# Three PSUM banks in turn for attention's transposed blocks and three for its scores, in place of two and four

## What was changed

Fills go through banks 3, 4 and 5 in turn, scores through banks 0, 1 and 2. A fill now waits for the `low` of the fill three before it, in place of two before. A score tile waits for the `masked` of a tile nearer to it than before; tile 8 still takes two neighbouring banks, and the order of the three banks alternates from pair to pair so that this fits. The order of the work on each engine stays as it was.

```diff
-        PT, PX, PY = (4, 5), 6, 7
+        SCORES, PT, PX, PY = 3, (3, 4, 5), 6, 7
...
+        def score_banks(p, i):
+            if i == NB - 1:
+                return (p % 2, p % 2 + 1)
+            return (((0, 2, 1), (2, 0, 1))[p % 2][i % SCORES],)
+
+        def minimum_ahead(p, i):
+            last = (NB + 1) * p + i + (i == NB - 1) - SCORES
+            return NB * (last // (NB + 1)) + min(last % (NB + 1), NB - 1) + 1 if last >= 0 else 0
...
+        def fill_bank(p, k):
+            return PT[(FILLS * p + k) % len(PT)]
...
             def score(n):
...
-                last = 10 * p + i + (i == NB - 1) - 4
-                if last >= 0:
-                    pe.wait_ge(lowest, NB * (last // 10) + min(last % 10, NB - 1) + 1)
-                bank = (10 * p + i) % 4
+                if minimum_ahead(p, i):
+                    pe.wait_ge(lowest, minimum_ahead(p, i))
+                banks = score_banks(p, i)
...
             def turn(p, k):
...
-                if FILLS * p + k >= 2:
-                    pe.wait_ge(pt_l, FILLS * p + k - 1)
-                if k == 1 and p >= 2:
+                if FILLS * p + k >= len(PT):
+                    pe.wait_ge(pt_l, FILLS * p + k - len(PT) + 1)
+                if k == len(PT) - 1 and p >= 2:
                     pe.wait_ge(r_copied, p - 1)
...
                     if u < EARLY:
-                        pe.wait_ge(lowest, STEPS - 2 + u)
+                        pe.wait_ge(lowest, STEPS - 1 + u)
```

More of the change, by code:

```diff
@@ L375, in stacked, with of_bank @@
             return bass.AP(full.tensor, full.offset, [[full.ap[0][0], P], [ROW, nb], [1, ni * P]])
-        def of_bank(k):
+        def fill_bank(p, k):
+            return PT[(FILLS * p + k) % len(PT)]
+        def of_bank(p, k):
             _, b, nb, i, ni = FILL[k]
-            full = psum[:, PT[k % 2], 0:nb * ni * P]
+            full = psum[:, fill_bank(p, k), 0:nb * ni * P]
             return full if nb == 1 or i < 4 else full.rearrange("p (b c) -> p b c", b=nb)
@@ L857, in high @@
                 rows = D if k == FILLS - 1 else P
-                nc.scalar.copy(stacked(pth, k)[0:rows], of_bank(k)[0:rows]).then_inc(pt_h, 1)
+                nc.scalar.copy(stacked(pth, k)[0:rows], of_bank(p, k)[0:rows]).then_inc(pt_h, 1)
             def copy_early(p):
@@ L1087, in masked @@
                     dve.wait_ge(exped, NB * (p - 1))
-                bank = (10 * p + i) % 4
+                banks = score_banks(p, i)
                 out_at, c_at = pr[:, at_tile(i):at_tile(i) + w], c8[:, p % 2, 0:w]
                 if i < NB - 1:
-                    src = psum[:, bank, 0:w]
+                    src = psum[:, banks[0], 0:w]
                 else:
-                    src = psum[:, bank:bank + 2, 0:w // 2]
+                    src = psum[:, banks[0]:banks[1] + 1, 0:w // 2]
                     out_at = out_at.rearrange("p (a c) -> p a c", a=2)
@@ L1114, in low @@
                     last = stacked(pth, k)
-                    nc.vector.tensor_tensor(last[D:P], of_bank(k)[0:D], last[0:D].bitcast(F32),
+                    nc.vector.tensor_tensor(last[D:P], of_bank(p, k)[0:D], last[0:D].bitcast(F32),
                                             ALU.subtract).then_inc(pt_l, 1)
                 else:
-                    nc.vector.tensor_tensor(stacked(ptl, k), of_bank(k), stacked(pth, k).bitcast(F32),
+                    nc.vector.tensor_tensor(stacked(ptl, k), of_bank(p, k), stacked(pth, k).bitcast(F32),
                                             ALU.subtract).then_inc(pt_l, 1)
@@ L1123, in copy_turned @@
                     dve.wait_ge(r_out[p % 2], 16 * (p // 2))
-                nc.vector.tensor_copy(rturn[:, p % 2, :], psum[0:NB, PT[1], P:2 * P]).then_inc(r_copied, 1)
+                nc.vector.tensor_copy(rturn[:, p % 2, :], psum[0:NB, fill_bank(p + 1, FILLS - 1), P:2 * P]).then_inc(r_copied, 1)
             def copy_late_a(p):
@@ L1411, in mask @@
                 p, i = tile_of(n)
-                bank, w = (10 * p + i) % 4, keys(i)
+                bank, w = score_banks(p, i)[-1], keys(i)
                 if i == NB - 1:
-                    bank, w = bank + 1, w // 2
+                    w = w // 2
                 nc.tensor.matmul(psum[:, bank, w - D:w], ident_b[:], mask_b[:], start=False,
@@ L1425, in score @@
                     pe.wait_ge(q_l, p + 1)
-                last = 10 * p + i + (i == NB - 1) - 4
-                if last >= 0:
-                    pe.wait_ge(lowest, NB * (last // 10) + min(last % 10, NB - 1) + 1)
-                bank = (10 * p + i) % 4
+                if minimum_ahead(p, i):
+                    pe.wait_ge(lowest, minimum_ahead(p, i))
+                banks = score_banks(p, i)
                 passes = ((qh, kh), (qh, kl), (ql, kh))
                 if i < RAW:
-                    nc.tensor.matmul(psum[:, bank, 0:w], qf[:, p % 2, i, :], kf[:, p % 2, 0:w], start=True, stop=False)
+                    nc.tensor.matmul(psum[:, banks[0], 0:w], qf[:, p % 2, i, :], kf[:, p % 2, 0:w], start=True, stop=False)
                 elif i < NB - 1:
                     for a, (q_, k_) in enumerate(passes):
-                        nc.tensor.matmul(psum[:, bank, 0:w], q_[:, p % 2, i - RAW, :], k_[:, p % 2, 0:w],
+                        nc.tensor.matmul(psum[:, banks[0], 0:w], q_[:, p % 2, i - RAW, :], k_[:, p % 2, 0:w],
                                          start=a == 0, stop=False)
@@ L1439, in score @@
                         for a, (q_, k_) in enumerate(passes):
-                            nc.tensor.matmul(psum[:, bank + j, 0:w // 2], q_[:, p % 2, i - RAW, :],
+                            nc.tensor.matmul(psum[:, banks[j], 0:w // 2], q_[:, p % 2, i - RAW, :],
                                              k_[:, p % 2, j * (w // 2):(j + 1) * (w // 2)],
@@ L1461, in turn @@
                         at = (b - b0) * ni + i - i0
-                        x = nc.tensor.transpose(psum[:, PT[k % 2], at * P:(at + 1) * P],
+                        x = nc.tensor.transpose(psum[:, fill_bank(p, k), at * P:(at + 1) * P],
                                                 pr[:, at_tile(i) + b * P:at_tile(i) + (b + 1) * P], ident[:])
@@ L1469, in turn_inverse @@
                 pe.wait_ge(inv_ok, p + 1)
-                return nc.tensor.transpose(psum[:, PT[1], P:2 * P], rinv[:, p % 2, :], ident[:])
+                return nc.tensor.transpose(psum[:, fill_bank(p + 1, FILLS - 1), P:2 * P], rinv[:, p % 2, :], ident[:])
             def head(p, h, i0, ni, dst, signal):
```

## What the kernel has to compute

```python
scores = scale * np.matmul(q, k.transpose(0, 1, 3, 2))
decay = cum[:, :, :, None] - cum[:, :, None, :]          # cum = cumsum(log f)
scores = np.where(causal, -1000000000.0, scores + decay)
scores = scores - np.max(scores, axis=-1, keepdims=True)
attn = np.exp(scores)
attn = attn / (np.sum(attn, axis=-1, keepdims=True) + 1e-09)
x = np.matmul(attn, v)                                   # attention
...
h = x @ w_in                                             # dense layer
g = np.where(h >= 1, h, np.where(h <= -1, 0.0, (h + 1) ** 2 / 4))
x = g @ w_out
...
h = np.maximum(x[mask] @ w1[e], 0.0)                     # expert e of each token
out[mask] = gate_w[mask, None] * (h @ w2[e])
```

## Baseline

| | before |
|---|---|
| median time | 856.62 us |
| profiled execution, its time / its span | 856.74 us / 854.5 us |
| TensorE matmul busy | 835.6 us (98%) |
| VectorE, ScalarE, GpSimd busy | 411.4, 395.5, 351.1 us |
| granted clock, mean | 0.997 |
| TensorE busy in 150 to 200 us (attention) | 48.01 of 50.00 us |
| TensorE busy in 250 to 300 us (dense layer) | 50.00 of 50.00 us |

### Profiler output for the unedited kernel

One profiled execution on the slowest core, in us unless ns is written; L12 is line 12 of the kernel. 1 busy time (PEld: TensorE's weight loads), 2 busy tenths in 40 slices (PEclk: granted clock), 3 DMA queues, 4 the chain that ended last, 5 costly groups with the idle time before them and its releaser, 6 DMA issues.

```text
span 854.5 us, 13804 instructions
## 1 busy us (share of the span) xinstructions
PE 835.6 (98%) x5018; PEld 781.9 (91%) x5019; DVE 411.4 (48%) x1002; ACT 395.5 (46%) x916; POOL 351.1 (41%) x366
## 2 busy tenths in 40 slices
PE   8999999999999999999999999999999999999996
PEld 5888888889999999999999999999998998998985
DVE  6877888787554454444444445455525210210201
ACT  6777777777665534534534544443332121211221
POOL 5665678773766211111102201084311592010285
PEclk9999999999999999999999999999999999999999
DMA  6676888872100201211031023242323354213041
GB/s 223 192 222 221 261 276 264 277 218 75 56 1 1 102 30 55 84 47 56 17 101 41 29 102 105 74 149 62 85 76 111 110 161 135 82 42 124 26 138 40
DMA packets 70941, 95.62 MB, mean 112 GB/s; under 512 B 7174, under 2 KB 47110, under 8 KB 70864
## 3 DMA queue, kind: packets, MB, share of 16 engines
q1 hardware_dynamic: 62688, 80.33, 30.6%
q10 hardware_dynamic: 6416, 9.59, 3.2%
q0 software_dynamic: 1760, 4.72, 1.5%
HBM read 70.87 MB, written 24.27 MB: 111 GB/s over the span
## 4 chain that ended last, share of the span: by engine, by line
PE 91%; ACT 4%; DVE 1%; issue 1%; DMA 1%; SPq 0%; POOL 0%; POOLq 0%; ACTq 0%
PE psum L1508 24%; PE psum L1510 24%; PE psum L1509 24%; PE psum L1479 5%; PE psum L1462 5%; PE psum L1435 4%; ACT pr L848 2%; ACT pth L858 2%; PE psum L1440 1%; DVE ptl L1118 1%; DMA qraw<-q 1%; PE psum L1591 1%; PE psum L1575 0%; PE psum L1576 0%; PE psum L1415 0%
## 5 line engine op out<-in xcount | busy, mean ns | idle before, releaser
L1508 PE MATMUL psum<-xh,winh 128*128 128x384 f32 x384 | 129.1, 336 | 0.0
L1508 PE MATMUL psum<-gh,wouth 128*128 128x384 f32 x384 | 128.3, 334 | 0.2 <-issue 0.2
L1509 PE MATMUL psum<-xl,winh 128*128 128x384 f32 x384 | 128.4, 334 | 0.0
L1510 PE MATMUL psum<-xh,winl 128*128 128x384 f32 x384 | 128.4, 334 | 0.0
L1510 PE MATMUL psum<-gh,woutl 128*128 128x384 f32 x384 | 128.3, 334 | 0.0
L1509 PE MATMUL psum<-gl,wouth 128*128 128x384 f32 x384 | 128.3, 334 | 0.0
L882 ACT ACTIVATE hpos<-psum,minus 128x384 f32<-128x384 f32 x96 | 55.9, 582 | 142.3 <-DVE hclip L1144 142.1
L1149 DVE TENSOR_TENSOR g<-hpos,hsq 128x384 f32<-128x384 f32 x96 | 64.7, 674 | 109.0 <-ACT hsq L884 109.0
L675 POOL TENSOR_TENSOR xst<-xst 128x384 f32<-128x384 f32 x24 | 24.6, 1025 | 175.6 <-DMA xst<-rinv_d 175.6
L1254 DVE SCALAR_TENSOR_TENSOR hl<-psum,hh 128x384 fp32r<-128x384 f32 x48 | 26.8, 557 | 139.5 <-ACT hh L938 139.5
L1153 DVE TENSOR_TENSOR gl<-g,gh 128x384 fp32r<-128x384 f32 x96 | 64.1, 668 | 61.0 <-ACT gh L915 61.0
(11 more groups left out here) (233 smaller groups left out, 1863.5 us busy)
## 6 DMA issues: line engine op xcount, KB each, us to landing
praw<-moe_w SPq DMA_DIRECT2D x48, 256.0 KB, 2.7
qraw<-q SPq DMA_DIRECT2D x15, 448.0 KB, 4.6
vraw<-vk SPq DMA_DIRECT2D x16, 320.0 KB, 3.4
xh<-yh_d SPq DMA_DIRECT2D x20, 256.0 KB, 4.2
xl<-yl_d SPq DMA_DIRECT2D x20, 256.0 KB, 4.5
kraw<-k SPq DMA_DIRECT2D x16, 288.0 KB, 3.7
xa_d<-xo SPq DMA_DIRECT2D x16, 288.0 KB, 3.9
xb_d<-xo SPq DMA_DIRECT2D x16, 288.0 KB, 4.2
```

What stands on the lines that cost most here:

```text
L1508: nc.tensor.matmul(psum_at, ah, bh, start=start, stop=False)
L1509: nc.tensor.matmul(psum_at, ah, bl, start=False, stop=False)
L1510: return nc.tensor.matmul(psum_at, al, bh, start=False, stop=stop)
```

## Measured

Faster: a run takes 0.97% less time than it did.

The kernel after takes 848.67 us (848.0 to 848.94) against 856.72 us (856.4 to 857.6) for the kernel before in the same runs: a ratio of 0.9903, with a 95% interval of 0.9886 to 0.992, so about 8 us faster.

What follows compares the result with a forecast made beforehand. The prediction took TensorE to bound attention and summed 856.6 - 6.3 (waits for `low` removed) + 1.0 (tile 8) + 0.7 (start) = 852.0 us; it said 852.2 us, range 850.4 to 856.3.

Steps and rivals of the forecast that it cites:

- Waits at fills 4 and 6: In attention, two waits for `low` in each pair should go, 0.19 and 0.24 us, about 6.3 us over attention.
- the listed waits: TensorE's waits for `low` in attention, claimed as its only repeated idle time there: 6.3 us in 30 waits.
- Fill 7: In each pair, its `low` would be over near 169.5, with TensorE still busy with fill 6, so no new wait.
- The price of three score banks: Tile 8 needs `masked` of tile 6, slack about 0.4 us: 0.13 us new wait in eight pairs, 1.0 us.
- the 0.7 us foreseen: At the start, the wait for the first `masked` comes a tile sooner, costing about 0.7 us.
- The feared way to slower: TensorE waits for `masked` at tiles 8, 0 and 1, 0.6 us a pair, about 860 us; chance of slower 0.11.

## Review

### Why the prediction was right in direction and too small

The prediction was 852.2 us, range 850.4 to 856.3. The measured 848.67 us lies below it: a gain of 8.05 us in place of 4.4.

**The main cause.** Attention is bound by TensorE, and it stood still several times in each pair of heads, for the subtraction on VectorE (`low`) that frees the PSUM bank of an earlier fill (a bank of transposed blocks, eight fills a pair, 0 to 7). The third fill bank removed these delays at three places: 0.35 us before fill 4, 0.40 before fill 6 and 0.24 before fill 0 of the next pair, 0.99 us a pair. Two new waits, before fill 7 and before tile 8, the widest score tile, gave back 0.15 us each, so a pair fell from 12.22 to 11.56 us. With the scores in three banks and the fills still in two, nothing was gained (856.88 us, ratio to before 1.0005). With three fill banks and the old wait put back at fill 0 alone the kernel took 853.39 us, with the old wait at fills 4 and 6 alone 852.19 us. The kernel before took 856.71 us in these runs. Neither leaves the full gain, so both parts carry it.

**Waits at fills 4 and 6: right in place, too small.** The prediction named these two and took them at the idle time that the profile prints, 0.19 and 0.24 us, 0.43 a pair. What they held up was 0.35 and 0.40 us, 0.75 a pair, read from start to start. The mask matmul ahead of them is printed 0.20 us long, while without a wait the next matmul starts 0.04 us behind its start. Its printed tail covers about 0.16 us of each stall. This term, 6.3 us in the sum, should have been about 11 (0.75 us in 15 pairs).

**A third wait: missed.** The prediction called the listed waits TensorE's only repeated idle time. Fill 0 also waited, for the `low` of fill 6, 0.24 us a pair. Of that only 0.08 us (171.66 to 171.74) was not covered by the tail of the matmul ahead, and the list had no row for it. Putting back this wait alone cost 4.7 us, more than its 0.24 us a pair: in the faster kernel TensorE reaches fill 0 earlier against the same `low`, and from the mask to fill 0 it was then 0.68 us, against 0.07 after the change.

The Trainium skill, page "Perfetto Trace Analysis", section "Identifying the Most-Contended Engine", says that the busy share of matmuls is a poor measure of how near TensorE is to its limit and that weight loads are better. The trace agrees: in one pair of 12.22 us matmuls were busy 11.71 us and weight loads 10.44 us, and after the change the pair fitted into 11.56 us with the same work. The 0.51 us that seemed idle were fewer than the 0.65 gained.

**Fill 7: the step failed.** TensorE was to be still busy with fill 6 when the `low` that fill 7 needs, now that of fill 4, ended. It is not: the four transposes of fill 6 are issued in under 0.5 us. What the step left out is that TensorE itself comes sooner: the mask matmul ahead of fill 6 started 0.40 us after the `low` of fill 4 before the change (169.18 against 168.78) and 0.05 us after it now (150.58 against 150.53). Fill 7 waits 0.30 us, where it had waited 0.15 before (seen with the old wait at fills 4 and 6 alone, where fill 6 to the last transpose took 0.58 us, against 0.73 before and 0.88 after). A loss of 0.15 us a pair that the sum lacked.

**The price of three score banks: right in place, too small.** Tile 8, which takes two banks and now needs `masked` of tile 6 (VectorE's pass that frees a score bank), was named as the tight place, at 1.0 us in all, by a slack of 0.4 us against a TensorE that comes 0.43 us sooner. TensorE came 0.55 us sooner: fill 1, the work ahead of tile 8, starts 0.68 us after that `masked` before (162.47 against 161.79) and 0.13 us after it now (155.60 against 155.47). So tile 8 waits 0.15 us in every pair from the fourth on, not only in the eight that also split x (VectorE's subtraction for the dense layer's input), and 0.29, 0.31 and 0.46 us more in three pairs. In these VectorE's subtraction for x took 0.94 to 1.12 us, in the other five pairs with this subtraction 0.54 to 0.61. Over the 14 pairs from the second to the last this is 2.9 us at tile 8. With `masked` of tile 6 moved ahead of one `low`, only 0.2 us of it was left, and the 14 pairs took 159.74 us in place of 163.13. At the start the 0.7 us foreseen was 0.4 to 0.5: that much later the tile of 320 keys starts in every kernel with three score banks.

**The sum, as measured.** 14 pairs at 0.65 us are 9.1 us; less the three longer stalls, 1.06 us, that is 8.0. Measured over them: 171.25 to 163.13 us, 8.12. The second pair began 0.57 us later, in part at a lower clock, the last pair gained another 0.55. The 8.10 us at the end of attention came through to the end of the span (8.0 us), as the prediction said they would: what follows is TensorE's work without such waits.

**The feared way to slower did not happen.** It had TensorE wait 0.6 us a pair for `masked` at tiles 8, 0 and 1, for a time of about 860 us. Of these only tile 8 waits in the steady pairs, 0.15 us.

### What to carry to other kernels

Price a stall by the distance between the starts of its neighbours, compared with a repetition of the same two instructions that does not wait, and not by the printed idle time: short stalls on TensorE can vanish behind the modelled tail of the matmul ahead. When a ring of buffers grows, list every wait on that ring, those with no row of idle time too, since each moves by one buffer. Where the bank comes from another ring, look at how the engine that frees that ring orders its work: here one exchange of two VectorE instructions won back most of what the lost bank cost in the steady pairs (846.72 us against 848.67).

### What the runs showed of the hardware

The start differs between executions. The mean granted clock from 14 to 18 us was 0.73 in the profile before, 0.64 after, 0.59 with three score banks and two fill banks, 1.00 with the old wait at fills 4 and 6, and 0.50 in the two kernels with the old wait at fill 0 and with `masked` of tile 6 moved ahead. 0.50 is the lower of the two levels, 1.2 GHz, and 1.00 the upper, 2.4 GHz. Against before the second pair then began 0.47 us earlier at a clock of 1.00 and 1.9 us later at 0.50. So about 2 us of an execution can hang on the start, and the stretch of 14 pairs is the cleaner measure. The five executions with the old wait at fill 0 fit this: three took 852.93 to 853.39 us at a mean clock of 0.998, two took 854.93 and 855.02 at 0.994. What sets the start's clock was not tried.

VectorE's subtraction for x and GpSimd's rounding of q get in each other's way. Three occasions after:

```profile
106.85 0.95 POOL L638 TENSOR_SCALAR qh<-qraw 128x896 fp32r<-128x896 f32 x1
107.25 0.94 DVE L1155 TENSOR_TENSOR xl<-xst,xh 128x384 fp32r<-128x384 f32 x1
...
153.87 2.04 POOL L626 TENSOR_TENSOR kl<-kraw,kh 128x576 fp32r<-128x576 f32 x1
154.07 0.54 DVE L1155 TENSOR_TENSOR xl<-xst,xh 128x384 fp32r<-128x384 f32 x1
...
176.98 0.94 POOL L638 TENSOR_SCALAR qh<-qraw 128x896 fp32r<-128x896 f32 x1
177.20 1.12 DVE L1155 TENSOR_TENSOR xl<-xst,xh 128x384 fp32r<-128x384 f32 x1
```

The first and third subtraction end 0.39 and 0.40 us after GpSimd's `qh` ends, though they began 0.40 and 0.22 us after it had begun. In the second, VectorE takes its 0.54 us, and GpSimd's `kl` takes 2.04 us where it takes 1.44 us without the overlap. One engine seems to wait for the other. The Trainium skill, page "SBUF — State Buffer", section "SBUF: two separate sides", describes an exclusive lock on a port pair that VectorE and GpSimd share; among others a VectorE instruction with two SBUF inputs, as this subtraction, competes for it with a GpSimd instruction that reads SBUF, and whichever starts first holds it for its whole instruction. The first and third rows agree with it. In the second GpSimd's printed start is the earlier one, by 0.20 us, and yet it is GpSimd that takes longer, so the printed starts do not tell who comes first when they lie this close. The cause was not isolated by a run of its own.
